# The first FFN's gate: exp, log and exp on ScalarE with a GpSimd product, against tanh, square and one reciprocal on VectorE

## The edit

With w = (1 - tanh(h/2))/2 the gate is h (2/(1 + w^2) - 1). ScalarE computes tanh(h/2) from PSUM and then w^2 as Square(0.5 - 0.5 tanh); VectorE computes (w^2 + 1)/2, its reciprocal, and (reciprocal - 1) h with `h` read from PSUM. The copy of `h` out of PSUM, the clip, the correction, the log and the second exp are gone, and GpSimd has no part in the gate. The PSUM bank of `h` is now given back by the last gate operation (`g_made`) and no longer by the copy. On VectorE `rest_of_g` (which makes `g_lo`) of the chunk before now comes first in a step; on ScalarE the rounding of the chunk before comes ahead of the whole gate. The gate of the second layer stays. The diff, without the declarations:

```diff
-                if free and layer == 0:
-                    pe.wait_ge(h_read, c - 1)
-                elif free:
+                if free:
                     pe.wait_ge(g_made, c - 1)
...
-            act.preload_act_table_set("natural_log_exp_and_others")
+            act.preload_act_table_set("exp_and_others")
...
-            def gate_1a(T, s, first):
+
+            def gate_1(T, s, first):
 
                 c, b = CHUNKS * T + s, s % 2
                 act.wait_ge(h_done, c + 1)
                 if not (first and s < 2):
-                    act.wait_ge(g_split, c - 1)
-                act.activation(u_sb[:, b, :], h_ps[:, b, 0:TOK], ACT.Exp).then_inc(u_made, 1)
-                act.copy(h_sb[:, b, :], h_ps[:, b, 0:TOK]).then_inc(h_read, 1)
-
-            def gate_1b(T, s):
-
-                c, b = CHUNKS * T + s, s % 2
-                act.wait_ge(n_made, c + 1)
-                act.activation(u_sb[:, b, :], n_sb[:, b, :], ACT.Ln, bias=two[:, 0:1]).then_inc(ln_made, 1)
-                act.wait_ge(ln_made, c + 1)
-                act.activation(u_sb[:, b, :], u_sb[:, b, :], ACT.Exp, scale=-1.0).then_inc(r_made, 1)
+                    act.wait_ge(g_made, c - 1)
+                act.activation(u_sb[:, b, :], h_ps[:, b, 0:TOK], ACT.Tanh, scale=0.5).then_inc(tanh_made, 1)
+                act.wait_ge(tanh_made, c + 1)
+                act.activation(u_sb[:, b, :], u_sb[:, b, :], ACT.Square, bias=half[:, 0:1],
+                               scale=-0.5).then_inc(w2_made, 1)
...
-                    if layer == 0:
-                        gate_1a(T, s, first)
                     if s > 0 or not (layer == 0 and first):
                         round_g(T, s - 1, layer == 0 and first)
                     if attend and step == 2:
                         spread_turned(a)
                     if layer == 0:
-                        gate_1b(T, s)
+                        gate_1(T, s, first)
                     else:
                         gate_2(T, s)
...
-            def gate_1a(T, s):
+            def gate_1(T, s):
 
                 c, b = CHUNKS * T + s, s % 2
-                dve.wait_ge(u_made, c + 1)
-                dve.tensor_scalar(u_sb[:, b, :], u_sb[:, b, :], EXP_20, None, ALU.min).then_inc(u_clip, 1)
-                dve.wait_ge(u_clip, c + 1)
-                dve.scalar_tensor_tensor(n_sb[:, b, :], u_sb[:, b, :], 2.0, u_sb[:, b, :],
-                                         ALU.add, ALU.mult).then_inc(n_made, 1)
-
-            def gate_1b(T, s):
-
-                c, b = CHUNKS * T + s, s % 2
+                dve.wait_ge(w2_made, c + 1)
+                dve.tensor_scalar(u_sb[:, b, :], u_sb[:, b, :], 0.5, 0.5, ALU.mult, ALU.add).then_inc(d_made, 1)
+                dve.wait_ge(d_made, c + 1)
+                dve.reciprocal(u_sb[:, b, :], u_sb[:, b, :]).then_inc(r_made, 1)
                 dve.wait_ge(r_made, c + 1)
-                dve.scalar_tensor_tensor(e_sb[:, b, :], n_sb[:, b, :], 2.0, u_sb[:, b, :],
-                                         ALU.add, ALU.mult).then_inc(e_made, 1)
-                dve.wait_ge(e_made, c + 1)
-                dve.scalar_tensor_tensor(e_sb[:, b, :], e_sb[:, b, :], 2.0, n_sb[:, b, :],
-                                         ALU.subtract, ALU.mult).then_inc(f_made, 1)
-                dve.wait_ge(f_made, c + 1)
-                dve.wait_ge(hr_made, c + 1)
-                dve.scalar_tensor_tensor(h_sb[:, b, :], e_sb[:, b, :], -1.0, h_sb[:, b, :],
-                                         ALU.mult, ALU.mult).then_inc(g_made, 1)
+                dve.scalar_tensor_tensor(h_sb[:, b, :], u_sb[:, b, :], -1.0, h_ps[:, b, 0:TOK],
+                                         ALU.add, ALU.mult).then_inc(g_made, 1)
...
+                    if s > 0 or not (layer == 0 and first):
+                        rest_of_g(T, s - 1)
                     if layer == 0:
-                        gate_1a(T, s)
+                        gate_1(T, s)
                     else:
                         gate_2a(T, s)
                     if attend and step == 0:
...
                         spread_turned(a)
                     if attend and step == 3:
                         gather_block(a)
-                    if s > 0 or not (layer == 0 and first):
-                        rest_of_g(T, s - 1)
                     if s == 1 and not (layer == 0 and first):
                         empty_y(T - 1, 0 if first else layer)
                     if s in X_SLOTS and layer == 0 and last:
                         round_x(T + 1, X_SLOTS[s])
-                    if layer == 0:
-                        gate_1b(T, s)
-                    else:
+                    if layer == 1:
                         gate_2b(T, s)
...
-            def h_times_r(T, s):
-
-                b = s % 2
-                pool.wait_ge(r_made, CHUNKS * T + s + 1)
-                pool.tensor_tensor(h_sb[:, b, :], h_sb[:, b, :], u_sb[:, b, :], ALU.mult).then_inc(hr_made, 1)
...
-            for s in range(CHUNKS):
-                h_times_r(0, s)
-                if s + W_AHEAD < CHUNKS:
-                    rest_of_weights(0, s + W_AHEAD)
-
-            with pool.Fori(1, TILES - 1) as T:
-                for s in range(CHUNKS):
-                    h_times_r(T, s)
-
-            for s in range(CHUNKS):
-                h_times_r(TILES - 1, s)
-                if s >= W_BEHIND:
-                    rest_of_weights(1, s - W_BEHIND)
-            for j in range(CHUNKS - W_BEHIND, CHUNKS):
+            for j in range(W_AHEAD, CHUNKS):
+                rest_of_weights(0, j)
+            for j in range(CHUNKS):
                 rest_of_weights(1, j)
```

More of the change, by code:

```diff
@@ L43 @@
 LAST = 2 * TILES - 1
-EXP_20 = 485165195.40979
 LEAD = 3
@@ L89, in attention_then_two_ffns @@
         gate_sb = sb("gate_sb", [P, 4 * 2 * TOK])
-        h_sb, u_sb, n_sb, e_sb = (gate_sb[:, 2 * TOK * i:2 * TOK * (i + 1)].rearrange("p (b n) -> p b n", b=2)
-                                  for i in range(4))
+        h_sb, u_sb = (gate_sb[:, 2 * TOK * i:2 * TOK * (i + 1)].rearrange("p (b n) -> p b n", b=2)
+                      for i in range(2))
         y_sb = sb("y_sb", [P, XT])
@@ L102, in attention_then_two_ffns @@
         row = sb("row", [P, SUB, 4, HEADS])
-        two = sb("two", [P, 1])
         half = sb("half", [P, 1])
@@ L145, in attention_then_two_ffns @@
         h_done = sem("h_done")
[L146 to L150, removed]
+        tanh_made = sem("tanh_made")
+        w2_made = sem("w2_made")
+        d_made = sem("d_made")
         r_made = sem("r_made")
-        e_made = sem("e_made")
-        f_made = sem("f_made")
-        hr_made = sem("hr_made")
         clip_made = sem("clip_made")
@@ L743, in _ @@
             dve.memset(home.k[HD:P, :, 0, :], 0.0).then_inc(zeros, 1)
-            dve.memset(two[:, :], 2.0)
             dve.memset(half[:, :], 0.5).then_inc(bias_set, 1)
```

## The program it belongs to

```python
# attention, 8 heads of 64, chunk = 64:
attn = softmax(scale * q_c @ k_c^T); x = attn @ v_c      # x: 2304 x 512
# first FFN
h = x @ w_in
sp = np.where(h > 20.0, h, np.log1p(np.exp(np.minimum(h, 20.0))))
g = h * np.tanh(sp)
x = g @ w_out
# second FFN
h = x @ w_in
g = np.where(h >= 1, h, np.where(h <= -1, 0.0, (h + 1) ** 2 / 4))
out = g @ w_out
```

## Where the time went without the edit

| | before |
|---|---|
| median of 3 runs | 964.08 us (963.58 to 964.47) |
| profiled execution, span | 962.8 us |
| TensorE matmul busy | 892.7 us (93%) |
| VectorE busy | 678.8 us (71%) |
| ScalarE busy | 439.1 us (46%) |
| GpSimd busy | 214.2 us (22%) |
| 250 to 400 us, all in the first layer | PE 144.43, DVE 140.72, ACT 89.32, POOL 39.49 us busy of 150 |
| 600 to 900 us, all in the second layer | PE 300.00, DVE 125.15, ACT 92.86, POOL 0.00 us busy of 300 |
| chain of waits, by engine | DVE 48%, PE 42%, issue 5%, ACT 4%, DMA 1% |

### One profiled run, no edit

One profiled execution on the slowest core, in us unless ns is written; L12 is line 12 of the kernel. 1 busy time (PEld: TensorE's weight loads), 2 busy tenths in 40 slices (PEclk: granted clock), 3 DMA queues, 4 the chain that ended last, 5 costly groups with the idle time before them and its releaser, 6 DMA issues.

```text
span 962.8 us, 14002 instructions
## 1 busy us (share of the span) xinstructions
PE 892.7 (93%) x5010; PEld 825.8 (86%) x5010; DVE 678.8 (71%) x1089; ACT 439.1 (46%) x829; POOL 214.2 (22%) x141
## 2 busy tenths in 40 slices
PE   6677799999999999999977799999999999999998
PEld 5677798998999999899977689999999999999997
DVE  6799999999998999999889874444344334443433
ACT  3554555655656656565544543233332323332322
POOL 3555422222222222222356550000000000000000
PEclk9988999999999999999988999999999999999999
DMA  7323101111111110221022230000000001000000
GB/s 207 115 75 117 55 12 61 40 34 54 33 33 47 50 33 11 65 91 39 33 87 66 89 110 1 33 33 19 14 33 33 33 0 33 33 0 0 33 1 33
DMA packets 28382, 45.48 MB, mean 47 GB/s; under 512 B 2496, under 2 KB 11712, under 8 KB 28352
## 3 DMA queue, kind: packets, MB, share of 16 engines
q1 hardware_dynamic: 27392, 44.44, 14.4%
q10 hardware_dynamic: 960, 0.66, 0.3%
HBM read 35.65 MB, written 9.44 MB: 47 GB/s over the span
## 4 chain that ended last, share of the span: by engine, by line
DVE 48%; PE 42%; issue 5%; ACT 4%; DMA 1%; ACTq 0%; DVEq 0%
PE y_ps L354 21%; DVE gate_sb L665 11%; PE h_ps L329 7%; PE h_ps L331 7%; PE h_ps L330 7%; DVE gate_sb L662 6%; DVE gate_sb L669 6%; DVE g_lo L690 6%; DVE gate_sb L655 5%; DVE gate_sb L653 3%; ACT gate_sb L486 2%; ACT gate_sb L488 2%; DVE x_lo L636 2%; DVE row L598 1%; DVE pt_bd L620 1%
## 5 line engine op out<-in xcount | busy, mean ns | idle before, releaser
L329 PE MATMUL h_ps<-x_hi,w_hi 128*128 (+1 forms) x768 | 258.4, 337 | 6.0 <-DVE gate_sb L669 5.1
L331 PE MATMUL h_ps<-x_hi,w_lo 128*128 (+1 forms) x768 | 258.5, 337 | 0.0
L330 PE MATMUL h_ps<-x_lo,w_hi 128*128 (+1 forms) x768 | 257.8, 336 | 0.0
L800 POOL TENSOR_TENSOR gate_sb<-gate_sb 128x384 f32<-128x384 f32 x96 | 126.5, 1318 | 330.9 <-ACT gate_sb L488 330.9
L677 DVE TENSOR_SCALAR gate_sb<-h_ps 128x384 f32<-128x384 f32 x96 | 53.5, 557 | 203.4 <-PE h_ps L331 203.4
L503 ACT CAST g_hi<-gate_sb 128x384 fp32r<-128x384 f32 x192 | 98.7, 514 | 190.9 <-DVE gate_sb L669 116.7
L354 PE MATMUL y_ps<-g_hi,w_hi 128*128 128x384 f32 x384 | 141.9, 370 | 43.6 <-DVE g_lo L690 38.5
L329 PEld LDWEIGHTS h_ps<-x_hi,w_hi 128*128 128x128 f32 x768 | 145.1, 189 | 11.0 <-issue 3.2
L330 PEld LDWEIGHTS h_ps<-x_lo,w_hi 128*128 128x128 f32 x768 | 144.6, 188 | 4.1
L494 ACT ACTIVATE gate_sb<-gate_sb,half 128x384 f32<-128x384 f32 x96 | 59.2, 617 | 191.9 <-DVE gate_sb L677 191.9
L331 PEld LDWEIGHTS h_ps<-x_hi,w_lo 128*128 128x128 f32 x768 | 144.5, 188 | 0.0
(11 more groups left out here) (94 smaller groups left out, 1009.4 us busy)
## 6 DMA issues: line engine op xcount, KB each, us to landing
w_raw<-w_in SPq DMA_DIRECT2D x32, 256.0 KB, 2.7
w_raw<-w_out SPq DMA_DIRECT2D x32, 256.0 KB, 3.0
scratch<-y_sb SPq DMA_DIRECT2D x6, 768.0 KB, 3.3
att_in<-scratch SPq DMA_DIRECT2D x6, 768.0 KB, 4.3
att_in<-q_blocks SPq DMA_DIRECT2D x16, 256.0 KB, 2.9
att_in<-v_blocks SPq DMA_DIRECT2D x16, 256.0 KB, 2.6
att_in<-k_blocks SPq DMA_DIRECT2D x31, 128.0 KB, 3.1
out<-y_sb SPq DMA_DIRECT2D x5, 768.0 KB, 3.5
```

Of the source, the lines that this page charges most:

```text
L329: pe.matmul(bank, a_hi, b_hi, start=(k == 0), stop=False)
L330: pe.matmul(bank, a_hi, b_lo, start=False, stop=False)
L331: mm = pe.matmul(bank, a_lo, b_hi, start=False, stop=(k == KD - 1))
L800: pool.tensor_tensor(h_sb[:, b, :], h_sb[:, b, :], u_sb[:, b, :], ALU.mult).then_inc(hr_made, 1)
```

## Forecast, written ahead of the run

The VectorE and ScalarE loop was to bound the first layer: 5.4 us against 5.18 over 82 chunks, +18 us, less some 8 us at the ends, gave 974 us, range 925 to 1035 us.

## On the chip

The kernel now needs 9.0% more time.

The changed kernel takes 1050.88 us (median of 4 runs, 1050.29 to 1051.65) against 964.28 us for the kernel before, measured with it (963.58 to 964.9). The ratio is 1.0901, with a 95% interval of 1.0885 to 1.0916: slower by 9.0%. The profiled execution spans 1049.3 us against 962.8 us, so 86.5 us are to be explained.

A forecast was written before the change was run, and what follows sets the result against it.

The forecast's parts named there:

- The gate sets the pace in the first layer, the second layer is TensorE's: First layer: VectorE and its handovers with ScalarE set the pace while TensorE waits; the second layer is TensorE's and stays unchanged.
- The reciprocal costs about 2.4 us, from a reciprocal of 8 elements at 202 ns: VectorE's added reciprocal of 384 elements in the gate: about 5.5 to 6 ns per element, about 2.4 us.
- The new order makes one loop of both engines, about 5.0 us long: First layer: ScalarE rounds chunk s-1 before starting chunk s, so VectorE and ScalarE operations with handovers form a 5.0 us loop.
- The softmax hides partly behind ScalarE's 1.6 us, and what is left is 0.4 us per chunk: VectorE's softmax work, partly hidden behind ScalarE's 1.6 us, plus ScalarE's own share: 0.4 us left per first-layer chunk.
- 5.18 us per chunk before: First layer of the kernel before: 82 chunks pass in 425 us, 5.18 us each, the base for comparison.
- Some 8 us back at the two ends: Ends of the first layer, where GpSimd splits weights and the gate's product crowded in: some 8 us gained.
- If an element costs 4.2 ns, 925 us; if 8 ns, 1040 us: Reciprocal's price: 4.2 ns gives a 4.8 us chunk, near 925 us; 8 ns a loop over 6 us, near 1040 us.

## Looking back

### Why the prediction was wrong

The kernel became slower, which was held likelier than faster (0.55 against 0.40), but by far more than was said. 974 us with a range of 925 to 1035 us was forecast, 10 us above the kernel before; 1050.88 us was measured, 86.6 us above it. The main cause of the outcome is the reciprocal on VectorE: it takes 2553 ns for 384 elements, 96 times 2.55 us or 245.1 us in all, and with a plain operation of the same shape in its place the changed kernel took 909.2 us, 141.7 us less and below the 964.28 us of the kernel before. The second cause is the order of the handovers around it: with only these moved, the changed kernel took 981.86 us, 69.0 us less. The two gains overlap: with the reciprocal replaced and the order left, a middle tile took 76.7 us, and 75.4 us in the variants where TensorE never waited. In the first tile the order went on costing time even so, since TensorE still stood 13.8 us in front of the transpose of the softmax. The prediction had the reciprocal nearly right; the second cause is what its sum missed.

Point by point:

- *The gate sets the pace in the first layer, the second layer is TensorE's.* Right. All of the difference lies in the first layer (+87.1 us by its steps, where the spans differ by 86.5 us).
- *The reciprocal costs about 2.4 us, from a reciprocal of 8 elements at 202 ns.* Nearly right. Measured 2553 ns, and 1353 ns for 192 elements: 6.25 ns per element on 152 ns, a little above the "5.5 to 6 ns" of the estimate. Over 96 chunks the error is 15 us. What a reciprocal is on this engine is told in the Trainium skill, "VectorE: DVE Perf Modes", section "First, the fixed hardware budget": an iterative division with a repeat count of 8 in a pipe where simple operations need one slice. The page gives no time; the trace agrees in kind, with 6.25 ns per element against 1.05 ns for a plain one (558 ns for 384 elements, 692 ns for 512).
- *The new order makes one loop of both engines, about 5.0 us long.* Right: 5.16 us in every step without softmax. When ScalarE made tanh and square before it rounded the chunk before, VectorE made `g_lo` ahead of the reciprocal, and the handovers were moved, the step fell to 4.20 us and the kernel to 946.3 us with the reciprocal still in it.
- *The softmax hides partly behind ScalarE's 1.6 us, and what is left is 0.4 us per chunk.* This is the step that failed. Measured are 102.3 us for a middle tile against 16 x 5.16 = 82.5 us without softmax, so 19.8 us per tile or 1.24 us per chunk, three times the estimate. Over the 64 chunks of the four middle tiles the missing 0.84 us makes 54 us of the 77 us between forecast and measured time; the loop, longer by 0.16 us than said, makes 10 us there, and the base below 12 us. The sum counted how long VectorE's operations are and never asked in whose list a wait stands. ScalarE had the exp of the softmax in front of the rounding of g, and it waited for a row maximum that VectorE made only after the whole gate: moving that one call one step later took 37.6 us off. TensorE stood up to 5.2 us (in the middle tiles) in front of the transpose of the probabilities, with the next chunk's second product and a first product behind it: letting it do its second product first, with ScalarE's copy moved too, took another 28.0 us off, while moving ScalarE's copy alone took off 2.4 us, because the wait only passed on to the next rounding and the next tanh, which TensorE kept waiting. In the kernel before, the same calls cost little: in one middle tile ScalarE waited 0.7 us for VectorE in front of the exp and TensorE 0.2 us in front of the transpose, against 14.8 and 15.0 us after the change. VectorE did the softmax there in the middle of the gate and was itself nearly full (busy 140.72 of the 150 us from 250 to 400 us).
- *5.18 us per chunk before.* A base that was too high for the middle. The stretch from 75 to 500 us held part of the first tile, with steps of up to 10.2 us, and of the last, with steps of up to 7.1 us; a middle tile took 80 us or 5.0 us per chunk. Against that base the middle tiles lost 22.4 us each, 89.7 us for the four.
- *Some 8 us back at the two ends.* 2.6 us were measured, but as the sum of two large and opposite terms: 15.5 us won in the last tile and 12.9 us lost in the first. With `g_lo` alone put back behind the next chunk's gate, 8.2 us of the first tile's loss were gone. When GpSimd was given a product per chunk again, unused by anyone, the last 15 steps of the layer rose from 77.4 to 96.1 us and the first tile from 118.2 to 124.7 us, but no middle tile by more than 0.2 us. So the relief at the end was real, and in the middle GpSimd's product would be free in the new kernel: in the step looked at it ended 0.15 us before VectorE's next operation with two operands in SBUF began. In the kernel before it was not free: without it that kernel took 926.74 us, 37.7 us less. So the change did win something by taking the product away, and the reciprocal and the order cost more than that.
- *If an element costs 4.2 ns, 925 us; if 8 ns, 1040 us.* Measured 6.25 ns, so the way to a faster kernel did not open. The price stayed below the 8 ns, and the time came above the 1040 us: a bound made of one unknown alone was too tight, because the second unknown, the order, lay outside of it. The stated range ended at 1035 us, even below this case of its own.

### What to carry to other kernels

Add up the walk (the round of operations that two engines make in turns), not each engine's work: where two engines hand a chunk back and forth, write down each engine's list, and for every wait in it ask what stands behind it in that list; one call moved by one step was worth 37.6 us here. Price an operation by two sizes and take the slope: a reciprocal of 8 elements looked harmless at 202 ns, and 384 of them took 2553 ns in the middle of a 5.16 us walk. And see which engine has room: log and exp on ScalarE in place of the reciprocal, with the handovers moved as well, gave 883.29 us, with TensorE 98% busy.

### What the runs showed of the hardware

Some of VectorE's operations were stopped by a running GpSimd operation until it ended; the reciprocal was not. The timeline of the changed kernel in its first tile, where GpSimd splits weights:

```profile
54.76 4.96 POOL L762 TENSOR_TENSOR w_lo<-w_raw,w_hi 128x1024 fp32r<-128x1024 f32 x2 [8.33 <-ACT w_hi L452]
...
55.13 2.40 DVE L662 TENSOR_TENSOR g_lo<-gate_sb,g_hi 128x384 fp32r<-128x384 f32 x1 [2.04 <-ACT g_hi L489]
...
57.45 2.49 DVE L637 TENSOR_SCALAR gate_sb<-gate_sb 128x384 f32<-128x384 f32 x1
```

The subtraction with two operands in SBUF took 2.40 us in place of 0.56, and the tensor_scalar, with one operand, 2.49 us in place of 0.36; both end within 0.4 us of the end of one of GpSimd's two operations of about 2.4 us. The reciprocal has a mean of 2553 ns over the whole kernel and in the first and the last tile of the layer alone, where GpSimd is at work. In the last tile the two run at the same time:

```profile
581.26 2.55 DVE L639 RECIPROCAL gate_sb<-gate_sb 128x384 f32<-128x384 f32 x1
...
581.85 2.38 POOL L762 TENSOR_TENSOR w_lo<-w_raw,w_hi 128x1024 fp32r<-128x1024 f32 x1 [456.43 <-ACT w_hi L452]
```

The last gate operation, with one operand in SBUF and `h` in PSUM, starts there at 583.85, 0.38 us before GpSimd is done, and takes its usual 0.55 us too. The Trainium skill, "Trainium Architecture — The Big Picture", section "What this means for kernel authors", calls the shared port pair of the two engines "an exclusive lock (not a bandwidth split)"; the trace agrees with that for the first two operations, by the numbers above. This is most of how the first tile came to steps of 11.36 us where the middle tiles have 7.0, and why the last tile, where the collisions fell on the reciprocal, kept its 5.16 us.

The granted clock of TensorE fell where TensorE waited: 0.91 of full speed from 250 to 400 us in the changed kernel, 1.00 there in the kernel before, without GpSimd's product too, and in the two fastest variants. At 410.54 us TensorE had waited 4.92 us in front of the softmax's transpose; then the matmuls of the second product took 0.52 us each where they take 0.33 us otherwise, so they ran at the lower of the two levels (1.2 GHz) for a while:

```profile
411.78 0.52 PE L345 MATMUL y_ps<-g_lo,w_hi 128*128 128x384 f32 x1
412.10 0.52 PE L345 MATMUL y_ps<-g_hi,w_lo 128*128 128x384 f32 x1
```

Their starts lie 0.32 us apart and not 0.17, which makes the 12 of them about 1.8 us longer, by this estimate. How much of that reached the end of the kernel was not measured by itself.
